# Moving VectorE's remainder of the next head's q from slot 1 to slot 2 of the odd steps

## The chip, the cores and the metric

The kernel runs on one core of one Trainium2 chip. The metric is the device time of one execution in microseconds (us), and lower is better.

## The reference, cut to what matters

Three stages follow one another, all in float32.

- Attention for 4 batches of 8 heads, 576 tokens, head size 64: causal softmax attention, plus a linear memory read, `phi(q) @ M_prev / (phi(q) @ z_prev)`, and a blend of the two with a gate per head, `g * mem_out + (1 - g) * local`.
- A first MLP over the 2304 tokens of width 512: `(sigmoid(x @ w_gate) * (x @ w_val)) @ w_out`, hidden width 1536.
- A second MLP, `(h * clip(h + 3, 0, 6) / 6) @ w_out` with `h = x @ w_in`, hidden width 2048.

## The kernel before, in words

Every matmul operand is split into two rounded float32 parts, a high one (made mostly by ScalarE) and a remainder, the low one (made by VectorE or GpSimd), so that one product is two or three matmuls. For q, `q_s` holds the scaled q rounded in its upper 64 partitions (and a copy below); `low_q` (line 1466, the instruction is line 1470) overwrites the lower 64 partitions with the remainder, and counts up `q_ready`.

The 32 heads are 16 pairs, and a pair is two **steps**, an even one (p = 0) and an odd one (p = 1). A step scores one head of pair n, transposes and multiplies the head before it, and beside that does a half of the work of one quarter of the first MLP for an earlier batch. All engines walk the same list of steps (`walk`, line 330): 5 pairs of lead-in, then 11 pairs beside the MLP (n = 5 to 15), then steps with the MLP alone, and then the second MLP. Ten of the odd steps beside the MLP (n = 5 to 14) call `low_q` for the first head of pair n + 1. Two of these ten are also "cut" steps, in which the finished x of a whole batch is split for the MLP (`cut_x`, line 1574 on VectorE, with `LOW_X` for the slots, and line 1181 on ScalarE).

A step has five **slots** (i = 0 to 4). The order in a slot is written out by hand for each engine, and every engine works strictly in its own order:

- TensorE (`step`, line 1022): the scores of tile i + 1; the MLP units of the slot by `FILL` (line 291); transposes of tile i - 1 of the head before. In an odd step the units are V4, V5 (slot 0), O0, O1 (slot 1), O2, O3 (slot 2), O4, O5 (slot 3), O6, O7 (slot 4). An O unit is one of 8 output units of the quarter. Scores of tile i wait until VectorE has masked tile i - 2 (`maxed`); output unit j waits until VectorE has added unit j - 2 to Y (`f_y`, line 954). The next even step begins with the scores of tile 1 and the gate units G0 and G1; G0 waits until VectorE has moved tile 2 of the odd step's transposed head (`lo_done`, in `gate_or_value`, line 912) and until 7 of the 8 output units are added; G1 waits for tile 3 and for all 8.
- VectorE (`step`, line 1669), odd step: the mask with the row maximum of tile i (`mask_tile`, L1562), the low part of transposed tiles (`move_lo`, L1509 and L1497), the additions of the output units (L1732, or a copy in the first quarter, L1730). Tile 2 and tile 3 of the transposed head are moved in slot 4, behind the additions of O6 and O7. `low_q` stands at the end of slot 1.
- ScalarE (`step`, line 1301), odd step, slot 3: the high part of transposed tile 1, the exponential of tile 3, then `high_w` (L1179) for weight blocks 4 and 5 of the next quarter; slot 4: the high part of transposed tile 2 (L1151), and so on. `high_w` of block 5 waits for the load of block 5.
- SyncE (SP, `step`, line 474) issues the loads. In an odd step: the next pair's q for phi, then a wait for `q_ready` and `k_ready` of head 2n + 2, then the two loads of head 2n + 3's q and k into the one buffer `qk_st` (L437), then the weight blocks 5 (`w_val`), 6, 7, 8 (`w_out`) into a ring of three staging buffers (L432), then the memory matrices.
- GpSimd (POOL): in every step it scales five probability tiles, makes k's two parts and v's two parts, and then the low parts of weight blocks (L665).

The lines that set this order around the change:

```python
FILL = ((("G0", "G1"), ("G2", "G3"), ("G4", "G5"), ("V0", "V1"), ("V2", "T", "V3")),
        (("V4", "V5"), ("O0", "O1"), ("O2", "O3"), ("O4", "O5"), ("O6", "T", "O7")))
CUT = ((((0, 6),), ((0, 7), (0, 8)), (), ((1, 0), (1, 1)), ()),
       ((), ((1, 2), (1, 3)), (), ((1, 4), (1, 5)), ()))
# SyncE, in step
if scoring and not is_last(n, p) and not is_last(n + p, 1 - p):
    ready(q_ready, u + 2)
    ready(k_ready, u + 2)
    load_qk(u + 2)
# TensorE, in gate_or_value
if t < 2 and n is not None:
    pe.wait_ge(lo_done, piece_head(n - 1, 0, t + 2) + 1)
```

`CUT` gives (quarters ahead, block) by slot for ScalarE and GpSimd; SyncE takes the same list three blocks further on.

Of the kernel before, what the change touches and what calls it, by code (L numbers as in the profile page):

```python
# [31 lines left out]
def attention_and_mlps(nc, qk_t, q_n, v_n, mem, z, beta, w_gate, w_val, w_out1, w_in, w_out2, out):  # L32
# [161 lines left out]
    with ExitStack() as ctx:  # L194
# [99 lines left out]
        def softmax_tiles(p, i):  # L294
            return {2: (2, 3), 3: ()}.get(i, (i,)) if p == 0 else (i,)
# [65 lines left out]
        def is_last(n, p):  # L361
            return isinstance(n, int) and 2 * n + p >= n_heads - 1

        def prepared(r):
            return r - (n_pairs - QPB)
# [1099 lines left out]
        def _(dve):  # L1465
# [45 lines left out]
            def row_scales(n, p):  # L1511
                u, o, nn = 2 * n + p, 1 - p, (n if p else n - 1)
                q5 = slice(0, QT)
                dve.wait_ge(exped, QT * u)
                dve.tensor_scalar(rsum_e[o][:, q5], rsum[o][:, q5], 1e-9, None, ALU.add).then_inc(sum_e, 1)
                dve.wait_ge(sum_e, u)
                dve.reciprocal(rinv[o][:, q5], rsum_e[o][:, q5]).then_inc(sum_r, 1)
                dve.wait_ge(sum_r, u)
                if known(nn, 1):
                    dve.wait_ge(normed, QT * (u - 2))  # L1520
                dve.tensor_scalar(rscale[o][:, q5], rinv[o][:, q5], gate_1mg[:, bass.ds(u - 1, 1)], None, ALU.mult).then_inc(rinved, 1)  # L1521
# [30 lines left out]
            def mask_tile(n, p, j):  # L1552
                u = 2 * n + p
                if known(n, 1):
                    dve.wait_ge(turned, whole_bank(n - 1, p, j))
                dve.wait_ge(scored, QT * u + j + 1)
                settled(dve, settled_dve)
                dst = prob[p][:, p_off[j]:p_off[j] + width[j]]
                bias = mask[:, (QT - 1 - j) * P:(QT - 1 - j) * P + width[j]]
                if j == QT - 1:  # L1560
                    dst, bias = [t.rearrange("p (a c) -> p a c", a=2) for t in (dst, bias)]
                dve.tensor_tensor_reduce(dst, score(p, j), bias, -1.0, MOST, ALU.add, ALU.min, nmax[p][:, j:j + 1]).then_inc(maxed, 1)  # L1562

            def x_sum(n, p, q):
                dve.wait_ge(xl_done, 2 * n + p - 1)
                dve.tensor_tensor(x_new[own(p), bass.ds(q, 1), :].rearrange("p a c -> p (a c)"), head_out(0, S)[own(p), :],
                                  x_low[own(p), :], ALU.add).then_inc(x_done, 1)
# [83 lines left out]
            def prep_sums(e):  # L1651
                j = e % 2
                dve.wait_ge(p_ld[j], 2 * DMA * (e // 2 + 1))
                if e >= 2:
                    dve.wait_ge(p_lo, PROD * (e - 1))
                (a11, a12), (a21, a22) = [[t[:, k * 2 * P:(k + 1) * 2 * P] for k in two] for t in raw_in[j]]
                dve.tensor_tensor(AS[j][:, 0, :], a11, a12, ALU.add).then_inc(p_sum, 1)
                dve.tensor_tensor(AS[j][:, 1, :], a21, a22, ALU.add).then_inc(p_sum, 1)
                dve.tensor_tensor(AS[j][:, 2, :], a11, a22, ALU.add).then_inc(p_sum, 1)
                dve.tensor_tensor(AS[j][:, 3, :], a12, a22, ALU.subtract).then_inc(p_sum, 1)  # L1660
                dve.tensor_tensor(AS[j][:, 4, :], a21, a11, ALU.subtract).then_inc(p_sum, 1)

            def first_sums(ks):
                dve.wait_ge(f_y, OU * (2 * QPB + 1))
                for k in ks:
                    a, b, op = x_sum_of(k, 0)
                    dve.tensor_tensor(XF[:, k, :, :], a, b, op).then_inc(xs_first, 1)

            def step(n, p, old, turn, scoring, r, b, q, cut):
                alone = not (scoring or old)  # L1670

                def moves(i, part=slice(None)):
                    for kind, j in MOVE[p][i][part]:
                        if (old if kind == "old" else turn):
                            move_lo(n, p, kind, j, r)

                for i in range(QT):
                    if alone and p == 0 and i == 1:
                        first_sums(((0, 1), (2,), (3,), (4,))[prepared(r)])
                    if alone and p == 0 and i == 2:  # L1680
                        prep_sums(prepared(r))
                    for j in softmax_tiles(p, i) if scoring else ():
                        if j < QT - 1 or p == 1:
                            mask_tile(n, p, j)
                    if i == 0 and turn:
                        row_scales(n, p)
                    if i == 1 and p == 1 and old:
                        x_sum(n, p, q)
                    if (p, i) == (1, 1) and turn:
                        move_lo(n, p, "phi", 0, r, 0)  # L1690
                    elif (p, i) not in ((0, 3), (0, 4), (1, 1), (1, 4)):
                        moves(i)
                    elif (p, i) == (0, 4):
                        moves(i, slice(0, 1))
                    if i == 1 and p == 0 and old:
                        x_sum(n, p, q)
                    if p == 0 and scoring and i == 1:
                        low_q(n, 1)
                        phi_sum(n)
                    if p == 0 and scoring and i == QT - 2:  # L1700
                        phi_scales(n)
                        phi_scaled(n)
                    for unit in FILL[p][i]:
                        if unit[0] == "V":
                            g = int(unit[1])
                            here = slice(None), g // 2, tokens(g % 2)
                            if alone:
                                dve.wait_ge(f_gout, GV * r + g + 2)
                            else:
                                dve.wait_ge(f_sig, FQ * r + g // 2 + 1)  # L1710
                            dve.wait_ge(f_val, GV * r + g + 2)
                            dve.tensor_tensor(h_val[here], h_gate[here], ps[:, unit_bank(GV + g, alone), 0:HALF], ALU.mult).then_inc(f_vout, 1)
                            if g == 0:
                                moves(i)
                            if g == 3:
                                moves(i, slice(1, None))
                            if g > 0:
                                hidden_lo(r, g - 1)
                            if g == GV - 1:
                                hidden_lo(r, g)  # L1720
                        if unit[0] == "O":
                            j = int(unit[1])
                            for x in {0: (0, 1), 2: (2,), 4: (3,), 6: (4,)}.get(j, ()) if not has_next_quarter(r) else ():
                                x_lower2(0, x)
                            y = Y[:, j // 2, bass.ds(b * S + (j % 2) * HALF, HALF)]
                            dve.wait_ge(f_out, OU * r + j + 2)
                            if known(r, 1):
                                dve.wait_ge(f_y, OU * r + j + 1)
                            if isinstance(q, int) and q == 0:
                                dve.tensor_copy(y, ps[:, out_bank(j, alone), 0:HALF]).then_inc(f_y, 1)  # L1730
                            else:
                                dve.tensor_tensor(y, ps[:, out_bank(j, alone), 0:HALF], y, ALU.add).then_inc(f_y, 1)  # L1732
                            if j == 0 and turn:
                                move_lo(n, p, "phi", 0, r, 1)
                            if j >= OU - 2:
                                moves(i, slice(j - (OU - 2), j - (OU - 2) + 1))
                            if cut is not None and j == OU - 2:
                                cut_x(cut, LOW_X[i])
                    if p == 1 and turn and i == QT - 1:
                        low_m(n)  # L1740
                    if cut is not None and p == 1 and i in LOW_X and i < QT - 1:
                        cut_x(cut, LOW_X[i])
                    if p == 0 and scoring and i == QT - 2:
                        mask_tile(n, p, QT - 1)
                    if p == 1 and scoring and i == 1 and not is_last(n, p):
                        low_q(n + 1, 0)

            walk(dve, lead, step)


# [87 lines left out]
```

## Time and profile before

| | |
|---|---|
| median of 3 runs | 1083.34 us (1083.08 to 1085.42) |
| the profiled execution | 1082.55 us |
| its span in the trace | 1080.8 us |
| TensorE busy with matmuls | 1050.2 us, 97% |
| VectorE, ScalarE, GpSimd busy | 718.1, 639.2, 541.8 us |
| granted clock of TensorE, mean | 0.997 |

The span is what the trace covers, from the first instruction to the last; 1.75 us lie around it. A timeline row is start, duration, engine, line, operation, output <- inputs, shapes, count; in brackets the idle time of the engine just before it and what ended it. PEld is TensorE's load of weights, which runs ahead of the matmuls (PE).

### The profile page before, as it was taken

What the parts mean: (1) busy time and instruction counts of PE and PEld (TensorE: products, weight loads), DVE (VectorE), ACT (ScalarE), POOL (GpSimd) and SP (SyncE); (2) the same over time, 40 slices, a digit from 0 to 9 for tenths busy, and PEclk for the clock granted to TensorE, in tenths of its full rate; (3) what the DMA queues carried; (4) which work ended last, traced back from release to release, by engine and by line L of the source; (5) the groups of instructions that cost most, each with busy time, mean ns of one, the idle gap of its engine ahead of it and who ended that gap; (6) DMA issues with size and microseconds to landing.
All of it is one profiled execution on the core that took longest, in us unless ns stands there. A gap on an engine that the chain in (4) does not pass through costs nothing.

```text
span 1080.8 us, 20594 instructions
## 1 busy us (share of the span) xinstructions
PE 1050.2 (97%) x6740; PEld 984.0 (91%) x6740; DVE 718.1 (66%) x1543; ACT 639.2 (59%) x1436; POOL 541.8 (50%) x560
## 2 busy tenths in 40 slices
PE   5999999999999999999999999999999999999998
PEld 4778999999999999999999999988888888888897
DVE  5997776777867867867735444566577555665553
ACT  5787676777776777776764343455556343454333
POOL 6897567568667667756644654247880011000000
PEclk8999999999999999999999999999999999999999
DMA  8553343442543443353224235354544544454411
GB/s 192 137 136 91 97 110 88 122 110 65 130 116 76 113 114 93 97 126 99 61 69 117 80 106 168 118 166 156 186 178 148 152 118 117 118 175 117 119 58 59
DMA packets 126348, 126.90 MB, mean 117 GB/s; under 512 B 12080, under 2 KB 92464, under 8 KB 126000
## 3 DMA queue, kind: packets, MB, share of 16 engines
q1 hardware_dynamic: 125968, 122.07, 40.2%
q10 hardware_dynamic: 288, 3.67, 0.9%
q8 instruction: 50, 0.82, 0.3%
q14 instruction: 42, 0.34, 0.1%
HBM read 106.30 MB, written 19.40 MB: 116 GB/s over the span
## 4 chain that ended last, share of the span: by engine, by line
PE 90%; DVE 6%; issue 2%; DMA 1%; ACT 1%; POOL 0%; SPq 0%; DVEq 0%; POOLq 0%; ACTq 0%
PE ps L808 85%; PE ps L849 4%; DVE q_s L1470 1%; PE ps L862 1%; DVE Y L1732 1%; DVE prob L1562 1%; DVE phit L1509 1%; DMA stage<-w_val 1%; DMA z_b<-z 0%; DVE phi L1543 0%; DVE Cb L1759 0%; DVE pt_lo L1509 0%; DVE Y L1730 0%; DVE x_lo L1577 0%; DVE znorm L1531 0%
## 5 line engine op out<-in xcount | busy, mean ns | idle before, releaser
L808 PE MATMUL ps<-x_hi,WG 128*128 128x288 f32 x1536 | 322.4, 296 | 0.4 <-DVE pt_lo L1509 0.4
L808 PEld LDWEIGHTS ps<-x_hi,WG 128*128 128x128 f32 x1536 | 250.9, 188 | 1.4 <-DVE pt_lo L1509 0.6
L808 PE MATMUL ps<-x_lo,WG 128*128 128x288 f32 x768 | 226.2, 294 | 0.0
L808 PE MATMUL ps<-XC,WC 128*128 128x384 f32 x1008 | 202.5, 336 | 2.1 <-DVE Cb L1759 1.7
L808 PEld LDWEIGHTS ps<-XC,WC 128*128 128x128 f32 x1008 | 180.3, 188 | 17.7 <-issue 3.2
L665 POOL TENSOR_TENSOR WG<-stage,WG 128x512 fp32r<-128x512 f32 x96 | 128.2, 1350 | 109.5 <-ACT WG L1179 109.5
L808 PE MATMUL ps<-h_hi,WO 128*128 128x288 f32 x768 | 165.6, 299 | 5.0 <-DVE Y L1732 3.7
L808 PE MATMUL ps<-wo,G_hi 128*128 128x512 f32 x540 | 168.0, 392 | 0.0
L808 PEld LDWEIGHTS ps<-x_lo,WG 128*128 128x128 f32 x768 | 144.3, 188 | 0.5
L1759 DVE TENSOR_TENSOR Cb<-ps,Cb 128x384 f32<-128x384 f32 x168 | 89.2, 555 | 83.0 <-PE ps L808 81.2
L693 POOL TENSOR_SCALAR prob<-prob,rscale 128x128 f32<-128x128 f32 (+4 forms) x160 | 104.0, 667 | 73.3 <-DVE rscale L1521 73.3
L808 PEld LDWEIGHTS ps<-h_hi,WO 128*128 128x128 f32 x768 | 126.2, 188 | 8.5 <-DVE Y L1732 6.2
L1196 ACT ACTIVATE prob<-prob,nmax 128x128 f32<-128x128 f32 (+4 forms) x160 | 96.4, 604 | 59.7 <-DVE nmax L1562 59.0
L808 PE MATMUL ps<-h_lo,WO 128*128 128x288 f32 x384 | 113.0, 294 | 0.0
L808 PEld LDWEIGHTS ps<-wo,G_hi 128*128 128x128 f32 x540 | 99.1, 188 | 10.8
L808 PE MATMUL ps<-wo,G_lo 128*128 128x512 f32 x270 | 107.2, 397 | 0.0
L1368 ACT ACTIVATE raw<-Cb 128x384 f32<-128x384 f32 x96 | 50.4, 525 | 78.3 <-DVE Cb L1759 76.6
L1562 DVE CUSTOM_DVE_ANT_0 prob<-ps,mask 128x128 f32<-128x128 f32 (+4 forms) x160 | 85.9, 538 | 7.9 <-PE ps L808 5.1
L808 PE MATMUL ps<-k_hi,q_s 128*128 128x128 f32 (+2 forms) x192 | 74.1, 392 | 14.1 <-DVE k_lo L1476 8.0
L1509 DVE TENSOR_TENSOR pt_lo<-ps,pt_hi 128x128 fp32r<-128x128 f32 (+4 forms) x120 | 58.5, 488 | 39.9 <-ACT pt_hi L1151 39.8
L1374 ACT ACTIVATE G_hi<-raw 128x384 fp32r<-128x384 f32 x96 | 50.6, 527 | 57.9 <-DVE raw L1763 57.8
L1362 ACT ACTIVATE Cb<-ps 128x384 f32<-128x384 f32 x96 | 45.4, 491 | 62.3 <-DVE Cb L1759 28.7
(137 smaller groups left out, 1977.6 us busy)
## 6 DMA issues: line engine op xcount, KB each, us to landing
WC<-w_in_parts SPq DMA_DIRECT2D x112, 256.0 KB, 2.7
stage<-w_out SPq DMA_DIRECT2D x64, 256.0 KB, 2.8
qk_st<-qk_t SPq DMA_DIRECT2D x54, 288.0 KB, 4.0
stage<-w_gate SPq DMA_DIRECT2D x48, 256.0 KB, 3.8
stage<-w_val SPq DMA_DIRECT2D x48, 256.0 KB, 3.2
w_in_parts<-WC SPq DMA_DIRECT2D x42, 256.0 KB, 2.0
qn_st<-q_n SPq DMA_DIRECT2D x16, 256.0 KB, 3.4
w_in_parts<-WC ACTq DMA_DIRECT2D x2, 1792.0 KB, 7.1
```

Of the source, the lines that this page charges most:

```text
L665: pool.tensor_tensor(lo, stage[k % NST][:, :], hi.bitcast(F32), ALU.subtract).then_inc(w_done, 1)
L693: pool.tensor_scalar(t, t, rscale[o][:, i:i + 1], 1.0, ALU.mult, ALU.mult).then_inc(normed, 1)
L808: return pe.matmul(o, l, r, start=start, stop=stop, skip_group_check=True)
L849: last = pe.transpose(ps[:, turn_bank(r, i), k * rows:k * rows + P], prob[odd][:, p_off[i] + k * P:p_off[i] + (k + 1) * P], ident[:, :])
L862: last = pe.transpose(ps[:, TURN if j == 0 else turn_bank(r, 0), o:o + P], phi[:, t, :], ident[:, :])
L1196: act.activation(dst, dst, ACT.Exp, scale=-1.0, bias=nmax[p][:, j:j + 1], accum_out=rsum[p][:, j:j + 1]).then_inc(exped, 1)
L1362: act.activation(Cb[y][:, :], prod_bank(s, i), ACT.Copy, scale=scale).then_inc(c_copy, 1)
L1368: act.activation(raw[y % 2][:, :], Cb[y][:, :], ACT.Relu, bias=3.0).then_inc(c_relu, 1)
L1374: act.activation(G_hi[y][:, :], raw[y % 2][:, :], ACT.Copy, scale=1.0 / 6.0).then_inc(g_hi_done, 1)
L1509: dve.tensor_tensor(dst, src, hi.bitcast(F32), ALU.subtract).then_inc(lo_done, 1)
L1562: dve.tensor_tensor_reduce(dst, score(p, j), bias, -1.0, MOST, ALU.add, ALU.min, nmax[p][:, j:j + 1]).then_inc(maxed, 1)
L1759: dve.tensor_tensor(Cb[y][:, :], prod_bank(s, i), Cb[y][:, :], ALU.add).then_inc(c_add, 1)
```

## The change

In the odd steps beside the MLP, VectorE calls `low_q(n + 1, 0)` at the end of slot 2 and no longer at the end of slot 1. In slot 2 it then stands behind the mask of tile 2, the moves of transposed tile 0 and of the last tile of phi, and the additions of O2 and O3; in the two cut steps it stands behind the remainder of x tile 0 too. Nothing else changes: no instruction is added or removed, and the other engines' orders stay.

```diff
                     if p == 0 and scoring and i == QT - 2:
                         mask_tile(n, p, QT - 1)
-                    if p == 1 and scoring and i == 1 and not is_last(n, p):
+                    if p == 1 and scoring and i == 2 and not is_last(n, p):
                         low_q(n + 1, 0)
```

## Rows read from the trace of the kernel before

**Rows 1.** The page: the chain that ended last, share of the span by engine.
```profile
PE 90%; DVE 6%; issue 2%; DMA 1%; ACT 1%; POOL 0%; SPq 0%; DVEq 0%; POOLq 0%; ACTq 0%
```

**Rows 2.** Waits of PEld, 97 to 600 us: us in total, times, longest.
```profile
PEld ps L808 <- DVE Y L1732: 6.2, 10, 0.8
PEld ps L808 <- DVE nmax L1562: 4.9, 9, 0.8
PEld ps L808 <- DVE Y L1730: 1.9, 3, 0.6
```

**Rows 3.** Timeline of VectorE, an even step (307) and an odd step (331 to 342).
```profile
307.39 0.76 DVE L1470 SCALAR_TENSOR_TENSOR q_s<-qk_st,q_s 64x576 fp32r<-64x576 f32 x1
...
331.82 1.64 DVE L1470 SCALAR_TENSOR_TENSOR q_s<-qk_st,q_s 64x576 fp32r<-64x576 f32 x1
333.49 0.56 DVE L1562 CUSTOM_DVE_ANT_0 prob<-ps,mask 128x384 f32<-128x384 f32 x1
...
334.78 0.82 DVE L1732 TENSOR_TENSOR Y<-ps,Y 128x288 f32<-128x288 f32 x2
...
341.06 0.56 DVE L1509 TENSOR_TENSOR pt_lo<-ps,pt_hi 128x384 fp32r<-128x384 f32 x1 [1.11 <-ACT pt_hi L1151]
```

**Rows 4.** Timeline of TensorE, the same odd step and the start of the next.
```profile
333.17 0.30 PE L808 MATMUL ps<-h_hi,WO 128*128 128x288 f32 x1
...
334.12 0.40 PE L808 MATMUL ps<-k_hi,q_s 128*128 128x288 f32 x1 [0.43 <-DVE nmax L1562]
...
335.30 0.40 PE L808 MATMUL ps<-h_hi,WO 128*128 128x288 f32 x1 [0.39 <-DVE Y L1732]
...
341.91 0.30 PE L808 MATMUL ps<-x_hi,WG 128*128 128x288 f32 x1
```

**Rows 5.** Timeline of SyncE, the same odd step: issues of loads.
```profile
333.76 1.14 SPq L437 DMA_DIRECT2D qk_st<-qk_t  x2
335.13 0.40 SPq L432 DMA_DIRECT2D stage<-w_val  x1
```

**Rows 6.** Timeline of ScalarE, the same odd step.
```profile
340.02 0.64 ACT L1179 ACTIVATE WG<-stage 128x512 fp32r<-128x512 f32 x1 [2.43 <-DMA stage<-w_val]
```

**Rows 7.** Timeline of the first odd step beside the MLP, three engines.
```profile
124.04 1.22 DVE L1470 SCALAR_TENSOR_TENSOR q_s<-qk_st,q_s 64x576 fp32r<-64x576 f32 x1
...
132.62 0.64 ACT L1179 ACTIVATE WG<-stage 128x512 fp32r<-128x512 f32 x1 [3.11 <-DMA stage<-w_val]
...
133.66 0.56 DVE L1509 TENSOR_TENSOR pt_lo<-ps,pt_hi 128x384 fp32r<-128x384 f32 x1 [1.91 <-ACT pt_hi L1151]
...
134.27 0.40 PE L808 MATMUL ps<-x_hi,WG 128*128 128x288 f32 x1 [0.40 <-DVE pt_lo L1509]
```

**Rows 8.** Timeline of the last odd step with this instruction, two engines.
```profile
498.67 1.53 DVE L1470 SCALAR_TENSOR_TENSOR q_s<-qk_st,q_s 64x576 fp32r<-64x576 f32 x1
...
507.09 0.56 DVE L1509 TENSOR_TENSOR pt_lo<-ps,pt_hi 128x384 fp32r<-128x384 f32 x1 [0.40 <-ACT pt_hi L1151]
...
508.65 0.30 PE L808 MATMUL ps<-x_hi,WG 128*128 128x288 f32 x1
```

**Rows 9.** Timeline of GpSimd, the same odd step.
```profile
331.56 3.04 POOL L665 TENSOR_TENSOR WG<-stage,WG 128x512 fp32r<-128x512 f32 x2
```

**Rows 10.** Timeline of the first cut step, VectorE, SyncE and ScalarE.
```profile
248.14 1.53 DVE L1470 SCALAR_TENSOR_TENSOR q_s<-qk_st,q_s 64x576 fp32r<-64x576 f32 x1
...
251.73 1.98 DVE L1577 TENSOR_TENSOR x_lo<-x_new,x_hi 128x576 fp32r<-128x576 f32 x1
...
251.06 0.52 SPq L432 DMA_DIRECT2D stage<-w_val  x1
...
255.65 1.14 ACT L1179 ACTIVATE WG<-stage 128x512 fp32r<-128x512 f32 x2
```

**Rows 11.** The page: DMA issues, KB each, median us to landing.
```profile
stage<-w_val SPq DMA_DIRECT2D x48, 256.0 KB, 3.2
```

**Rows 12.** Windows near the kernel's start: busy time and count by engine, then PEclk.
```profile
16.00:20.00 4.00, 1.32 (x7) 1.21 (x7) 3.83 (x10) 1.18 (x4) 3.17 (x4) 0.50 1.15 277
```

## The prediction

> **What bounds the kernel now.** I read the chain of work that ended last first: TensorE holds 90% of it and VectorE 6% [rows 1], so an edit on VectorE pays or costs only by what it does to TensorE's waits. Next the waits of TensorE's weight loads in the stretch beside the first MLP: 4.9 us behind row maxima (nmax) and 6.2 + 1.9 us behind additions to Y, 13.0 us in all, one or two of each per odd step [rows 2]. Two of those waits, at the listed maximum of 0.8 us, stand before O6 in the two cut steps; 13.0 - 1.6 = 11.4 us, 1.1 us a step, stand right behind low_q. The timelines show it: low_q holds VectorE from 331.82 for 1.64 us, the mask of tile 2 and the additions of O2 and O3 come after it, and TensorE stops at 334.12 for that maximum and at 335.30 for that addition [rows 3, 4]. So there are 11.4 us that the change can win.
>
> The same step also shows a second chain. SyncE issues the q and k loads at 333.76, 0.3 us after low_q ends at 331.82 + 1.64 = 333.46, and w_val's block 5 behind them at 335.13 [rows 3, 5]. ScalarE waits for that block until 340.02, 2.43 us [rows 6]. Only then, strictly in its order, does it make the high part of transposed tile 2; VectorE, which waited 1.11 us for that, starts the low part at 341.06 and ends at 341.62 [rows 3], and G0, which needs it, starts at 341.91 [rows 4]. The slack of this chain is 341.91 - 341.62 - 0.05 = 0.25 us. The 0.05 is from the first odd step, where the chain already binds: ScalarE waits 3.11 us for w_val until 132.62, VectorE's low part ends at 134.22 and TensorE, having waited, starts at 134.27 [rows 7]. In the last step the slack is 508.65 - 507.65 - 0.05 = 0.95 us [rows 8]. So this chain, low_q -> SyncE -> w_val -> ScalarE -> VectorE -> G0, lies 0 to 1 us behind TensorE, and its head is what the change moves back.
>
> **The change, part by part.** Nothing is added; ten instructions move.
>
> What is taken from slot 1: the mask of tile 2 starts at 331.82 and no longer at 333.49, and the 2.1 us of work from there to the end of the two additions (333.49 to 335.60) would end at 333.93 [rows 3]. O3's last matmul ends at 333.17 + 0.30 = 333.47 [rows 4]; with 0.46 us for its addition (about half the pair's 0.82 [rows 3], plus the release) that gives 333.95. Either way about 334.0. Scores and O4 then wait for nothing: 1.1 us a step back for TensorE, **-11.4 us**.
>
> Where low_q starts: at 334.0, 2.2 us later than 331.82. I take 2.2 for all ten steps.
>
> How long it lasts there: 0.76 us in an even step, 1.64 in this odd one, where GpSimd's weight remainders run from 331.56 to 334.60 [rows 3, 9]; 1.22 and 1.53 in two others [rows 7, 8]. In its new place it overlaps only the tail of GpSimd's work. Bounds 0.76 and 1.64; I take 0.8, near the lower row, as GpSimd is nearly done. The GPSIMD Engine Reference of the Trainium skill (Key points) says that GpSimd shares its SBUF interfaces with VectorE where VectorE reads two SBUF inputs, as low_q does. By that rule the duration follows GpSimd's end, and the trace agrees (0.76 against 1.64).
>
> q_ready therefore comes at 334.8 instead of 333.46, 1.35 us late in this step. Who waits: TensorE's next scores with it, at about 341, covered by 6 us. SyncE, behind it the q and k loads, block 5 and the w_out blocks. The q and k are wanted by the next even step's head, after 341.91 [rows 4]; 1.35 us of that is covered by several. Block 5 is not covered: 340.02 + 1.35 = 341.37 on ScalarE, VectorE's low part ends at 342.97, G0 starts at 343.0 and not at 341.91: **+1.1 us net** for this step, with the 1.1 us of gain already inside it. TensorE would reach G0 at 341.91 - 1.1 = 340.8, so the recovered time is given back and more, as one wait of 2.2 us at G0.
>
> The same subtraction (2.2 + 0.8 - low_q's old duration - slack): the first step 3.0 - 1.22 - 0 = 1.8; the last 3.0 - 1.53 - 0.95 = 0.5; the five others that are not cut 1.7, 0.5, 0.8, 0.6, 1.0 (one of them had low_q at 0.76 in the old place too, hence 1.7). Eight steps: **+8.0 us**.
>
> The two cut steps: low_q also falls behind x_lo, 1.98 us [rows 10]. In the old place it ended at 249.67. Now 248.14 + 2.2 + 1.98 + 1.53 = 253.85, 4.2 us late, since GpSimd works on its own x remainders there and both of VectorE's would be slow; with both at 0.76 it is 2.2 us late. Block 5 was issued at 251.06 and, with the 4.9 us of the model step (335.13 to 340.02 [rows 5, 6]), cut to 4.5 here because ScalarE did not wait, landed near 255.6; ScalarE took it as the second of two from about 256.2 [rows 10], slack 0.6. Net +1.6 to +3.6 each; I take 3.5, since GpSimd is busy there. In these steps a further remainder of x and O7's addition stand between the low parts of tiles 2 and 3, so I see nothing that would absorb it. Two steps: **+7.0 us**.
>
> The other waits at the new place: with low_q ending at 334.8, the mask of tile 3, one move and O4's addition end near 336.2, while TensorE reaches O6 near 336.9. If low_q lasts 1.64 us, TensorE waits some 0.4 us at O6, which only shortens its wait at G0. The even steps and the rest keep their distances: each odd step's delay is passed on whole.
>
> Sum: 8.0 + 7.0 = +15.0 us on the profiled execution, 1082.55, whose span is 1080.8: 1097.6. The median of the runs is 0.8 us above the profiled one, so **1098.4 us**.
>
> Bounds of the unknowns: low_q at 1.6 instead of 0.8 us in eight steps +6.4; cut steps at 1.6 each -3.8; the way from low_q's end to ScalarE was 6.6 us here and 132.62 - 125.26 = 7.4 in the first step [rows 3, 6, 7], so it may well be 0.8 us shorter or longer in any step, -8 or +8 if all went one way, more likely half that.
>
> **The rivals.**
>
> Faster (the other side). Mechanism: w_val lands sooner after its issue when it is issued later, so ScalarE is ready before TensorE reaches G0. It decides at a landing 2.2 us shorter than now: 4.9 - 2.2 = 2.7 us from issue. For it: over the kernel the median landing of these blocks is 3.2 us [rows 11]; with that the model step's G0 would start 0.6 us earlier than now. Against it: block 5 goes out behind the same q and k loads as before, and these are what holds it up. Price: all of the 11.4 us back gives 1072; with 3.2 us, some -7, 1076. I give 1074. The DMA page of the Trainium skill (DMA: Bandwidth & Descriptors, Anatomy of one DMA) fits a GpSimd-issued transfer with 2.0 us plus its bytes over 436 GB/s, 2.6 us for 256 KB. By that rule the stall at G0 would vanish and the estimate would be 1072. The trace disagrees for this queue and this place: 4.9 us.
>
> No change. The way from low_q's end to G0 shortens by about 1.5 us only (15.0 / 10), because less of other traffic lies in front, and the win at scores and O4 is paid back exactly. For it: the slack differs by 1 us between steps. Against: the first step has none. 1083.
>
> Worse than forecast. low_q lasts 1.6 us at its new place as well, +6.4: 1104.8. It needs GpSimd's work to reach 2 us further; it ends at 334.60 [rows 9], so only the tail is there.
>
> The clock. Near the kernel's start, TensorE busy 1.32 of 4 us was granted 0.50, the 1.2 GHz level [rows 12]. If the wait of 2 us at G0 brought that about, a 4 us stretch at half speed costs 2 us, ten of them 20: 1118. Against: the waits of up to 0.8 us now leave the clock at 2.4 GHz, and TensorE is busy on both sides of G0.
>
> That the change doesn't do what it says I exclude: the orders are fixed, and the ten calls are the ones named.
>
> **How the numbers follow.** About 0.2%, 2.2 us, is what a measurement of this kernel can tell from no change. Chances: forecast 0.68, worse 0.09, clock 0.03, no change 0.06, faster 0.14. Slower is 0.68 + 0.09 + 0.03 = 0.80, same 0.06, faster 0.14. The forecast's own range is 1088 to 1105; reaching down to the upper part of the no-change case gives 1084 to 1107, and leaves out the faster case, half of no change and the clock.
>
> **What would show it.** Right: the waits of TensorE behind nmax and Y in the odd steps are gone; a wait on pt_lo before G0 of about 2 us stands in each of the ten next even steps; ScalarE's wait for w_val grows from 2.4 to about 4 us; low_q lasts about 0.8 us. Wrong: w_val lands under 3 us after its issue, or G0 starts without a wait on pt_lo, or low_q is still at 1.6 us. The prediction falls as a whole if G0 is released by something else than ScalarE's high part of tile 2.

## The result and the profile after

The changed kernel takes 1104.48 us (median of 4 runs, 1103.1 to 1107.07) against 1083.21 us; the ratio is 1.0196, with a 95% interval of 1.0171 to 1.0221. It is slower by 21.3 us. The forecast was 1098.4 us, 15.2 us slower. The profiled execution took 1103.73 us with a span of 1101.9 us, and its mean granted clock is 0.991 where it was 0.997.

First the waits of TensorE's weight loads beside the first MLP, 97 to 620 us, the view of [rows 2] (a little further, as the kernel is longer), and then those of the matmuls themselves:

```profile
PEld ps L808 <- issue: 11.4, 8, 2.6
PEld ps L808 <- DVE pt_lo L1509: 8.1, 4, 2.2
PEld ps L808 <- DVE Y L1732: 5.5, 3, 2.6
```

```profile
PE ps L808 <- DVE pt_lo L1509: 17.0, 10, 2.5
PE ps L808 <- DVE Y L1732: 4.7, 2, 2.3
```

The waits behind nmax are gone, and so are those behind the addition of O2 (and the copies of L1730). In their place stand ten waits for a low part of a transposed tile, 17.0 us together, and two of 2.3 us behind an addition to Y. Eight of the ten are about 2 us long; the two behind the cut steps are 0.5 and 0.6 us. The weight loads' view puts a part of the ten down to "issue"; the matmuls' view puts them whole to pt_lo. The chain that ended last names the new member, to be set beside [rows 1]:

```profile
PE 84%; DVE 5%; DMA 4%; issue 3%; ACT 2%; SPq 1%; ACTq 0%; DVEq 0%
```

DMA had 1% of the chain and has 4% (44 us of 1101.9). The load of w_val is on the path that sets the end.

The odd step of [rows 3 to 6], now. VectorE:

```profile
342.51 0.46 DVE L1732 TENSOR_TENSOR Y<-ps,Y 128x288 f32<-128x288 f32 x1
342.89 0.55 DVE L1562 CUSTOM_DVE_ANT_0 prob<-ps,mask 128x384 f32<-128x384 f32 x1
...
345.17 0.87 DVE L1470 SCALAR_TENSOR_TENSOR q_s<-qk_st,q_s 64x576 fp32r<-64x576 f32 x1
...
353.15 0.56 DVE L1509 TENSOR_TENSOR pt_lo<-ps,pt_hi 128x384 fp32r<-128x384 f32 x1 [3.35 <-ACT pt_hi L1151]
```

SyncE, ScalarE and TensorE:

```profile
346.35 1.14 SPq L437 DMA_DIRECT2D qk_st<-qk_t  x2
347.72 0.40 SPq L432 DMA_DIRECT2D stage<-w_val  x1
...
352.11 0.63 ACT L1179 ACTIVATE WG<-stage 128x512 fp32r<-128x512 f32 x1 [3.96 <-DMA stage<-w_val]
...
353.76 0.40 PE L808 MATMUL ps<-x_hi,WG 128*128 128x288 f32 x1 [1.84 <-DVE pt_lo L1509]
```

The old place was right behind O1's addition, which ends at 342.97; low_q now starts at 345.17, 2.2 us behind it, and lasts 0.87 us. SyncE issues q and k 0.3 us after its end (346.04), block 5 goes out at 347.72, and ScalarE has it at 352.11, having waited 3.96 us (2.43 before [rows 6]). VectorE's low part of tile 2 ends at 353.71, and G0 starts 0.05 us later. Every link of the chain that the prediction named is there.

What the prediction had priced only as a rival is in the windows view (columns: length, then busy time and count of PE, PEld, DVE, ACT and POOL, then PEclk, DMA share, GB/s), around this G0:

```profile
353.00:355.00 2.00, 1.24 (x9) 1.24 (x10) 1.53 (x3) 1.69 (x5) 1.09 (x1) 1.00 0.00 0
355.00:359.00 4.00, 4.00 (x21) 3.98 (x19) 1.80 (x11) 2.36 (x7) 2.43 (x5) 0.57 0.33 82
```

After the wait TensorE is busy all the time, but with a granted clock of 0.57 over 4 us, so most of them at 1.2 GHz. A mean clock of 0.991 over 1101.9 us is 0.009 x 1101.9 / 0.5 = 19.8 us at 1.2 GHz. In the kernel before it was 0.003 x 1080.8 / 0.5 = 6.5 us, all of it near the start [rows 12], where this trace has none. The trace of after has six slow stretches. TensorE has ten waits of 1.7 to 2.5 us there, eight before G0 and two before O6 in the cut steps, and six of the ten have such a stretch beside them.

### The profile page after: what moved, and what is told of

It is laid out like the page before. It is cut to its first block, busy times and chain, and to the rows that moved or that the text cites. A ratio compares the mean times of both kernels' runs of the same rounds, so it can differ in the third digit from the quotient of the medians.

```text
span 1101.9 us, 20594 instructions
## 1 busy us (share of the span) xinstructions
PE 1058.2 (96%) x6740; PEld 994.1 (90%) x6740; DVE 711.7 (65%) x1543; ACT 636.9 (58%) x1436; POOL 532.6 (48%) x560
## 4 chain that ended last, share of the span: by engine, by line
PE 84%; DVE 5%; DMA 4%; issue 3%; ACT 2%; SPq 1%; ACTq 0%; DVEq 0%
PE ps L808 80%; DMA stage<-w_val 4%; PE ps L849 3%; DVE q_s L1470 1%; SPq L437 1%; PE ps L862 1%; DVE prob L1562 1%; DVE pt_lo L1509 1%; ACT pt_hi L1151 0%; DMA qk_st<-qk_t 0%; DVE phit L1509 0%; DVE phi L1543 0%; DVE Cb L1759 0%; ACT WG L1179 0%; DVE Y L1730 0%
## 5 line engine op out<-in xcount | busy, mean ns | idle before, releaser
L808 PE MATMUL ps<-x_hi,WG 128*128 128x288 f32 x1536 | 328.4, 300 | 17.1 <-DVE pt_lo L1509 17.0
L808 PEld LDWEIGHTS ps<-x_hi,WG 128*128 128x128 f32 x1536 | 255.2, 191 | 20.0 <-issue 11.4
L808 PE MATMUL ps<-x_lo,WG 128*128 128x288 f32 x768 | 228.7, 298 | 0.0
L808 PEld LDWEIGHTS ps<-XC,WC 128*128 128x128 f32 x1008 | 180.3, 188 | 17.7 <-issue 3.2
L665 POOL TENSOR_TENSOR WG<-stage,WG 128x512 fp32r<-128x512 f32 x96 | 122.9, 1294 | 134.4 <-ACT WG L1179 134.3
L808 PEld LDWEIGHTS ps<-x_lo,WG 128*128 128x128 f32 x768 | 146.8, 191 | 0.5
L1179 ACT ACTIVATE WG<-stage 128x512 fp32r<-128x512 f32 x96 | 56.9, 620 | 51.4 <-DMA stage<-w_val 50.8
L808 PE MATMUL ps<-k_hi,q_s 128*128 128x128 f32 (+2 forms) x192 | 74.8, 395 | 11.1 <-DVE k_lo L1476 8.5
```

Of the source, the lines that this page charges most:

```text
L665: pool.tensor_tensor(lo, stage[k % NST][:, :], hi.bitcast(F32), ALU.subtract).then_inc(w_done, 1)
L808: return pe.matmul(o, l, r, start=start, stop=stop, skip_group_check=True)
L1179: act.activation(w_block(k)[0], stage[k % NST][:, :], ACT.Copy).then_inc(w_hi, 1)
```

## The experiments

Two theories were set against each other at first. The **load theory** is the prediction's: low_q's end releases SyncE, SyncE's loads hold up ScalarE, ScalarE holds up tile 2's parts, and these hold up G0. The **VectorE theory** is the plain one: low_q at its new place makes VectorE's own later work late. A third, the **clock theory**, came with the profile of after: the clock's fall behind the waits costs time of its own.

### Block 5 ahead of low_q's chain, with the change

In odd steps SyncE issues block 5 before it waits for q_ready (two places of SyncE's step; "..." marks what lies between):

```diff
+                first_here = r is not None and p == 1
+                if first_here:
+                    stage_block(r + 1, (q + 1) % QPB, 5) if has_next_quarter(r) else None
                 if scoring and not is_last(n, p) and not is_last(n + p, 1 - p):
                     ready(q_ready, u + 2)
...
+                        if first_here and x == 0:
+                            continue
```

> The changed kernel, but in odd steps SyncE issues the load of weight block 5 ahead of its wait for q_ready and of the q and k loads. Load theory (low_q's end -> SyncE -> w_val -> ScalarE -> tile 2's low part -> G0): block 5 is issued when GpSimd has finished block 2, some 1.5 us before low_q's end, and with no q and k loads in front; ScalarE's 4 us wait for w_val goes, the wait before G0 (17.0 us in all in the changed kernel's trace) goes, and the 11 us freed at the scores and O4 are kept: 1072 to 1077 us, the upper end if the waits before O6 in the two cut steps (2.3 us each) stay. VectorE theory (low_q in slot 2 makes VectorE's own later work late, and TensorE waits for that): SyncE's order does not matter, 1100 to 1104 us.

Measured: 1076.46 us (1076.14 to 1077.01), ratio to the kernel before 0.9937 (0.992 to 0.9953). TensorE's waits, 97 to 620 us:

```profile
PE ps L813 <- DVE Y L1737: 4.8, 3, 2.3
```

The ten waits on pt_lo are gone, and only the two before O6 (and a small third) are left. SyncE in a plain odd step:

```profile
331.97 0.38 SPq L432 DMA_DIRECT2D stage<-w_val  x1
334.05 1.15 SPq L437 DMA_DIRECT2D qk_st<-qk_t  x2
335.52 3.51 SPq L432 DMA_DIRECT2D stage<-w_out  x3
```

w_val now goes out 2.1 us ahead of the q and k loads, where it used to follow them by 1.4. It also lands sooner. Here is this one load in the view of DMA issues (size, us from issue to landing), first in the changed kernel and then in this run:

```profile
stage<-w_val SPq DMA_DIRECT2D x1, 256.0 KB, 4.4
stage<-w_val SPq DMA_DIRECT2D x1, 256.0 KB, 2.8
```

One edit on SyncE is worth 28 us (1104.5 to 1076.5) though VectorE does the same in the same order. The VectorE theory has fallen: VectorE's order alone does not make the loss.

### The same edit without the change

> The kernel before with the same new order on SyncE. Load theory: in the kernel before, the chain over w_val lies 0 to 1 us behind TensorE and binds only in the first step (0.4 us); so its waits behind nmax and Y stay and nothing is gained: 1081 to 1084 us, with ScalarE's wait for w_val gone. VectorE theory: 1083 us too. If it came out clearly faster, the chain bound more of the kernel before than its trace shows.

Measured: 1082.57 us, ratio 0.9997 (0.9987 to 1.0007). No difference, as both expected. The slack of 0 to 1 us in the kernel before was real slack, and the load order alone is worth nothing; the change alone costs 21 us; the two together win 6.7 us. TensorE's waits are those of before, but for the one of 0.4 us on pt_lo in the first step [rows 7], which is gone:

```profile
PE ps L813 <- DVE Y L1737: 4.1, 10, 0.6
PE ps L813 <- DVE nmax L1567: 3.3, 9, 0.6
PE ps L813 <- DVE Y L1735: 1.2, 3, 0.4
```

### The loads late, low_q early

The kernel before, with one more wait on SyncE: in odd steps the q and k loads, and block 5 behind them, also wait for VectorE's addition of O3.

```diff
                 if scoring and not is_last(n, p) and not is_last(n + p, 1 - p):
+                    if p == 1:
+                        ready(f_y, OU * (r + 1) + 4)
                     ready(q_ready, u + 2)
```

> The kernel before, with low_q in its old place, but in odd steps SyncE also waits for O3's addition before the q and k loads, some 2.1 us after low_q's end. Load theory: the old waits behind nmax and Y stay, and a wait on pt_lo before G0 comes in on top: 2.1 us less slack in each step, eight steps 12 us and two cut steps 3 us, 1098 us, and up to 1103 us if the clock falls in these waits as it does in the changed kernel. VectorE theory: VectorE does the same in the same order, 1083 us.

Measured: 1101.64 us (1098.24 to 1102.54), ratio 1.016 (1.0139 to 1.0181). TensorE's waits, 97 to 620 us:

```profile
PE ps L810 <- DVE pt_lo L1511: 11.6, 8, 1.9
PE ps L810 <- DVE Y L1734: 3.7, 9, 0.6
PE ps L810 <- DVE nmax L1564: 2.5, 7, 0.7
PE ps L810 <- POOL WG L667: 2.1, 2, 1.5
```

The old waits are all there and 11.6 us on pt_lo come on top: the loss is made by the loads being late, with VectorE's order untouched. One line was not foreseen: behind the second cut step (0.6 us) and behind the last step (1.5 us) G0 waits for GpSimd's low part of a weight block.

### G0 without the wait for the tiles

TensorE no longer waits for tiles 2 and 3 before G0 and G1. The wait guards the MLP's banks against the last transposed tiles of the lead-in, so it is needed in the first pair alone.

```diff
-                if t < 2 and n is not None:
+                if t < 2 and isinstance(n, int) and n == LAG:
                     pe.wait_ge(lo_done, piece_head(n - 1, 0, t + 2) + 1)
```

> The changed kernel, but G0 and G1 wait for the low parts of tiles 2 and 3 only in the first pair beside the MLP, where those tiles lie in the MLP's banks; later they lie in others. Load theory: ScalarE still waits about 4 us for w_val in each odd step, but TensorE does G0 and G1 (3.2 us) meanwhile and next needs the tiles for the product with the memory; most of the wait of 2 us disappears: 1074 to 1080 us. VectorE theory, or if G0 is really released by an addition to Y: no change, 1100 to 1104 us.

Measured: 1096.06 us (1092.82 to 1096.79), ratio 1.011. Better than 1104.5, so G0 was released by that wait, but far from 1074 to 1080. The expectation missed what comes next in the same chain. TensorE and VectorE around one G0, which starts at 348.74:

```profile
350.31 0.56 DVE L1509 TENSOR_TENSOR pt_lo<-ps,pt_hi 128x384 fp32r<-128x384 f32 x1 [3.52 <-ACT pt_hi L1151]
350.78 0.45 DVE L1732 TENSOR_TENSOR Y<-ps,Y 128x288 f32<-128x288 f32 x1
```

```profile
351.28 0.40 PE L808 MATMUL ps<-x_hi,WG 128*128 128x288 f32 x1 [0.79 <-DVE Y L1732]
...
353.96 0.58 PE L808 MATMUL ps<-pt_hi,v_hl 128*128 128x128 f32 x2 [0.49 <-DVE pt_lo L1509]
```

G1 (351.28) needs O7's addition, and on VectorE that addition stands behind the low part of tile 2. Then the product with v waits for a low part again. One wait of 1.84 us has become two of 0.79 + 0.49 us. What was late was VectorE, and TensorE has several reasons to wait for it. The waits of the weight loads add up to 23.2 us here against 25.0 in the changed kernel, so only 1.8 of the 8.4 us won is waiting. The trace has two slow stretches and not six, and most of the gain goes with that.

### Half the dose and double the dose

The dose is how late q_ready comes. First, low_q in slot 2 ahead of O2's and O3's additions:

```diff
+                    if p == 1 and scoring and i == 2 and not is_last(n, p):
+                        low_q(n + 1, 0)
                     for unit in FILL[p][i]:
...
-                    if p == 1 and scoring and i == 2 and not is_last(n, p):
-                        low_q(n + 1, 0)
```

> The changed kernel with low_q in slot 2 but ahead of O2's and O3's additions, behind the mask and the moves: half the dose. Load theory: q_ready comes 0.9 to 1.3 us later than in the kernel before instead of 1.4 to 2.2; against slacks of 0 to 1 us that leaves 0.4 us in a plain step, 1.3 in the first two, 0.7 in a cut step: 5 to 7 us, 1088 to 1090 us. The wait behind nmax goes, the one behind O2's addition stays. VectorE theory (O3's and O4's additions late): about as slow as the changed kernel or slower, 1104 us.

Measured: 1087.7 us (1086.67 to 1090.25), ratio 1.0046 (1.0032 to 1.0059), just under the expected 1088 to 1090. The largest wait on pt_lo is 1.2 us, and the mean clock is 1.000:

```profile
PE ps L808 <- DVE pt_lo L1509: 6.6, 10, 1.2
PE ps L808 <- DVE Y L1734: 3.6, 4, 1.1
PE ps L808 <- DVE Y L1732: 2.6, 3, 1.3
```

low_q in slot 3 (`i == 3`), behind O5's addition:

> The changed kernel with low_q one slot later still, behind O5's addition: double dose. Load theory: q_ready comes some 3 us later than in the changed kernel, and the wait before G0 takes it whole in the eight plain steps, 24 us, and 1 to 2 us in a cut step, where low_q no longer stands before O4's addition: 1129 to 1134 us, and more if the clock falls oftener. VectorE theory: no more of VectorE's urgent work stands behind low_q, so the time falls back to 1075 to 1085 us.

Measured: 1145.62 us (1144.86 to 1146.26), ratio 1.0575. It lies above the range that was expected, and the VectorE theory expected a recovery. TensorE waits 49.6 us on pt_lo:

```profile
PE ps L808 <- DVE pt_lo L1509: 49.6, 10, 5.3
PE ps L808 <- DVE Y L1732: 0.6, 2, 0.3
```

Against 17.0 + 4.7 us in the changed kernel that is 28.5 us more, about what the load theory has (24 + 2 to 4). The other 12.6 of the 41.1 us are beyond its sum. The mean clock is 0.97, 0.03 x 1144.3 / 0.5 = 69 us at 1.2 GHz against 19.8. In every one of the ten waits, about 5 us each, the clock falls 1.4 to 2.0 us before the wait ends and stays low for some 5 us of work. Matmul by matmul, against the kernel before, these ten stretches cost 23 us and the changed kernel's six 9 us; the difference of 14 accounts for the 12.6. This is the first of them:

```profile
136.00:138.00 2.00, 0.00 (x0) 0.00 (x0) 0.00 (x0) 0.00 (x0) 0.00 (x0) 0.98 1.03 261
138.00:145.00 7.00, 5.11 (x22) 5.11 (x23) 3.33 (x13) 4.62 (x11) 3.56 (x6) 0.52 0.25 87
145.00:148.00 3.00, 3.00 (x22) 2.93 (x22) 0.00 (x0) 2.43 (x6) 2.92 (x4) 1.00 0.01 5
```

In the first of these windows the DMA engines alone work (share 1.03): TensorE, VectorE, ScalarE and GpSimd all stand still until block 5 has landed.

### TensorE kept busy in the wait

Before G0's wait TensorE does twelve matmuls whose result is not used:

```diff
+                if t == 0 and n is not None and not (isinstance(n, int) and n in (LAG, LAG + QPB, LAG + 2 * QPB, n_pairs)):
+                    for _ in range(12):
+                        mm(ps[:, unit_bank(t, alone), 0:HALF], WG[:, 0, 0, 0, 0:P], x_hi[:, 0, 0:HALF], True, True)
                 if t < 2 and n is not None:
```

> The changed kernel, with 12 matmuls of 288 columns whose result is not used, put before G0's wait for tile 2 in seven pairs (not the first, not those behind the cut steps); they write the place that G0 overwrites. They last about 1.6 us and the wait before G0 is 1.7 to 2.5 us there, so G0 starts when it did. Clock theory (a part of the loss beyond my sum comes because the granted clock falls to 1.2 GHz for 3.4 us after some of these waits, six times in the changed kernel's trace and 1.7 us each where TensorE is the bound): with TensorE busy in the wait, the clock stays at 2.4 GHz in these pairs, four fewer falls, 1097 to 1100 us. Rival (the falls cost nothing, for they lie in time that TensorE waits anyway): 1104 to 1106 us.

(The condition leaves eight pairs, not the seven that the expectation names.) Measured: 1098.99 us (1097.43 to 1099.95), 5.5 us under the changed kernel, with 96 matmuls more. G0 is released as before and TensorE waits 6.4 us on pt_lo instead of 17.0; the rest is filled. The windows near G0, which is at 353.49 here:

```profile
352.00:355.00 3.00, 2.71 (x21) 2.48 (x20) 1.80 (x6) 2.42 (x6) 1.29 (x1) 1.00 0.16 58
355.00:358.00 3.00, 3.00 (x23) 2.94 (x22) 1.53 (x9) 2.67 (x7) 1.70 (x4) 1.00 0.40 109
```

The clock stays at 2.4 GHz, and the mean is 0.996. The trace has two falls besides the one at the end, both beside waits in or right behind a cut step, where nothing was filled in. So the falls do cost time: 5.5 us for four, 1.4 us each, of the 4 x 1.7 = 6.8 us expected. The two kernels were each compared with the kernel before and not with each other, so the 5.5 us carry both intervals, some 2 to 3 us; the sign is clear (1099.95 at most against 1103.1 at least).

### A version faster than both

With block 5 out of the chain, low_q can wait longer, and in the cut steps it no longer needs to stand before O4's addition:

```diff
-                    if p == 1 and scoring and i == 2 and not is_last(n, p):
+                    if p == 1 and scoring and i == (2 if cut is None else 3) and not is_last(n, p):
```

> block5_first_late, with low_q in slot 3 in the two cut steps alone. Load theory with block 5 out of the chain: low_q is wanted by nobody soon, and the two waits of 2.3 us before O6, behind low_q and a remainder of x on VectorE, shrink to 0.5 us or less: 1072.5 to 1074 us against 1076.5. Rival (the q and k loads are then late for the next head): above 1077 us.

Measured: 1071.32 us (1070.73 to 1071.53), ratio 0.989 (0.9875 to 0.9905), a little under the expected range. TensorE's waits, 97 to 620 us, and the chain that ended last:

```profile
PE ps L813 <- DVE Y L1737: 0.8, 3, 0.3
```

```profile
PE 93%; DVE 4%; issue 2%; ACT 1%; DMA 0%; SPq 0%; DVEq 0%; ACTq 0%
```

And with low_q in slot 3 in all ten steps:

> low_q_slot_3 (1145.6 us) with block 5's load issued ahead of the wait for q_ready. Load theory: the place of low_q no longer matters, because only block 5's load made it urgent; the q and k loads still have 5 us or more until the next step wants them: 1071 to 1073 us, as block5_first_cut_slot_3. Rival (a part of the 62 us that low_q_slot_3 lost came from the q and k themselves or the w_out blocks being late): 1080 us or more.

Measured: 1071.42 us (1070.65 to 1072.02), ratio 0.9887 (0.987 to 0.9903). With low_q at the very place where it made the kernel take 1145.6 us, the kernel now takes 1071.4. The whole of that loss hung on the load of block 5 behind q_ready. The q and k themselves, and the w_out blocks, are as late as they were and cost nothing that the time shows.

## Why the prediction was right, and where it was short

The sign, the place and the mechanism were right, and the time lay in the range. The sum of 15.0 us, though, was too large for the cut steps and had no clock in it, and the two faults partly cancelled: that the time came out within 6 us is in part luck. Point by point:

- **The 11.4 us to win.** Right. The waits behind nmax and the additions went, and once the loads are out of the way they stay won: 1082.6 (the kernel before, measured beside it) to 1071.3 us is 11.3.
- **low_q 2.2 us later, and 0.8 us long.** Right: 2.2 and 0.87 us. Across the eight plain steps it lasts 0.76 to 0.97 us. One reading behind it was too simple: the 0.76 us of the even step [rows 3] is no case of GpSimd being done. It is busy there all the time, first with k's low part until 307.48 and then with an instruction of one input:

```profile
307.46 1.01 POOL L658 TENSOR_SCALAR v_hl<-v_st 128x320 fp32r<-128x320 f32 x1
```

  Where GpSimd does nothing (changed kernel, at 127.43, 303.01 and 519.54), low_q takes 0.76 us as well, so the forecast stood.
- **The chain over w_val and +1.1 us net in a plain step.** Right in kind and size: ScalarE's wait 3.96 us where "about 4" was forecast, G0's wait 1.84 us where 2.2 was. Over the eight plain steps the waits of the weight loads grew by 7.9 us, and the sum had 8.0. The two-way test (SyncE's order repaired with the change, SyncE's loads held back without it) shows that the loads make the loss, and the three places of low_q (1087.7, 1104.5, 1145.6) that it grows with how late they are.
- **The cut steps.** Right in kind, and twice too large. I had the remainder of x and low_q both slow behind each other at 1.98 + 1.53 us; VectorE in the first cut step shows 2.02 + 1.86:

```profile
257.57 2.02 DVE L1577 TENSOR_TENSOR x_lo<-x_new,x_hi 128x576 fp32r<-128x576 f32 x1
259.62 1.86 DVE L1470 SCALAR_TENSOR_TENSOR q_s<-qk_st,q_s 64x576 fp32r<-64x576 f32 x1
```

  What I had not placed is where the wait would stand: 2.3 us of it are before O6, behind O4's addition, and only 0.5 to 0.6 before G0, where a wait of about 2 us was forecast for all ten. And the two steps together gave 3.2 us of growth in the waits of the weight loads, where the sum had 7.0. A term was missing: I counted 0.6 us of slack, that of block 5 before ScalarE takes it, and not the slack that follows before G0. In the kernel before, first cut step, VectorE's low part ends at 257.76 and G0 starts 1.2 us later (and as much in the second):

```profile
257.20 0.56 DVE L1509 TENSOR_TENSOR pt_lo<-ps,pt_hi 128x384 fp32r<-128x384 f32 x1 [0.17 <-ACT pt_hi L1151]
258.99 0.30 PE L808 MATMUL ps<-x_hi,WG 128*128 128x288 f32 x1
```

  That takes 3.5 us a step down to 2.3; the rest, to the 1.6 measured, is open.
- **The clock.** This is the term that was short. I had it as a rival with a chance of 0.03, all ten waits or none, and dismissed it because "the waits of up to 0.8 us now leave the clock at 2.4 GHz, and TensorE is busy on both sides of G0". Waits of 0.8 us said nothing about waits of 2 us. It came in part, beside the forecast mechanism and not instead of it: six falls for ten waits of about 2 us. In the slow stretch behind the G0 above, matmuls start every 0.24 us (355.80, 356.04) and not every 0.13; some 14 matmuls times 0.11 is 1.5 us, and matmul by matmul against the kernel before the six come to 1.4 to 1.6 us each. With four of the falls taken away the kernel takes 1099.0 us, 15.8 us above the kernel before. That this is so near to my 15.0 is chance: that run still has two falls, and the cut steps were over-counted. The table sets the two terms, the waits of the weight loads (97 to 620 us; 13.9 us in the kernel before) and 1.5 us for each slow stretch there, beside the measured difference from the kernel before:

| run | growth of the waits, us | slow stretches | estimate, us | measured, us |
|---|---|---|---|---|
| the changed kernel | +11.1 | 6 | +20.1 | +21.3 |
| loads_late_alone | +14.7 | 2 | +17.7 | +18.5 |
| g0_free_late | +9.3 | 2 | +12.3 | +12.9 |
| low_q_before_additions | +5.2 | 0 | +5.2 | +5.1 |
| block5_first_late | -8.2 | 1 | -6.7 | -6.7 |
| block5_first_cut_slot_3 | -12.3 | 0 | -12.3 | -11.3 |

  So of the 21.3 us about 11 are the forecast mechanism, where I had 15.0, and about 9 are the clock, where I had nothing.
- **The faster rival.** Excluded by the row: w_val landed 4.4 us after its issue (347.72 to 352.11), close to the 4.9 of before. The Trainium skill's fit in DMA: Bandwidth & Descriptors (Anatomy of one DMA), which describes transfers issued by GpSimd, gave 2.6 us; the measurement decides, and here the q and k loads are issued ahead of it on the same queue. Issued ahead of those loads, the same block landed 2.8 us after its issue (block5_first_late), close to the fit; so the reason that I gave against this rival, the loads in front, holds.

## What to carry to other kernels

Before an instruction is moved because its result is wanted late, list everything that its semaphore releases, the queue of loads first: here nobody needed the q for 6 us, but a load that had nothing to do with it stood behind the same wait, with no slack. If such a load is found, move it ahead of the wait first; each edit alone gave nothing or a loss, both together 0.6%, and 1.1% with low_q later still in the cut steps. Count the slack of a chain to its very end, and not to the first engine that has some. And a forecast wait of TensorE of about 2 us should get a clock term with a probability for each wait, since such waits had a fall beside them in some cases, those of up to 1.6 us in none, and those of 5 us in all.

## What the runs showed of the hardware that I had not expected

- TensorE's clock beside a wait. With waits of up to 1.3 us (low_q_before_additions) the mean granted clock is 1.000, and no wait of up to 1.6 us beside the first MLP, in any of these runs, has a fall beside it. Of the changed kernel's ten waits of 1.7 to 2.5 us six have a stretch at 1.2 GHz beside them; counted over this and the four other runs that have such waits it is 13 of 20 (a fall that begins within 1.5 us of the wait's end counts as beside it). Of the ten waits of about 5 us all ten have one, and the stretches are longer. Length alone does not decide: in block5_first_late TensorE has the same wait of 2.33 us in both cut steps, and only the first is followed by a fall, in which 21 matmuls start in 4 us and not 35:

```profile
254.00:258.00 4.00, 4.00 (x21) 3.98 (x21) 2.64 (x6) 3.20 (x7) 2.53 (x2) 0.57 0.88 213
419.00:423.00 4.00, 4.00 (x35) 4.00 (x34) 3.32 (x6) 3.38 (x8) 2.54 (x2) 1.00 0.84 218
```

  What decides it is not explained here.
- VectorE beside GpSimd. The same low_q took 0.76 us with GpSimd idle, 0.76 to 1.0 us beside GpSimd's scaling of v, an instruction of one input (which then took up to 1.01 us, and 0.46 at 341.52 of the changed kernel), and mostly 1.5 to 1.9 us beside its remainders of weights and of x, which have two inputs; GpSimd's pair of weight remainders took 2.53 us in the changed kernel, where low_q comes only at its end, against 3.04 us before [rows 9]:

```profile
342.90 2.53 POOL L665 TENSOR_TENSOR WG<-stage,WG 128x512 fp32r<-128x512 f32 x2
```

  So the move also gave GpSimd 0.5 us back in this step, which nobody was waiting for.
